# Placing chunk 0's first products between the steps of the last two attention pairs

## The edit

Chunk 0's tokens get split parts of their own (`x0_s`), made after pair 12's step, and TensorE issues the four product halves of blocks f = 0 and f = 1 between the steps of pairs 14 and 15; blocks 2 to 7 follow after the last values. w2 is loaded, cast and subtracted in four column blocks of 512 x 256 in place of four row blocks: blocks 0 and 1 after the steps of pairs 13 and 14, blocks 2 and 3 during chunk 0's products. The last pair's `take_means` (ScalarE) and `combine` (VectorE) go in between chunk 0's first steps. The load of the gate weights `wg`, whose place `x0_s` takes, waits for the end of chunk 0's products. GpSimd executes a drain ahead of the last expert's scatters.

```diff
--- before.py
+++ after.py
@@ -92,6 +92,8 @@
     PIECE = D
     NP1 = KD * F // PIECE
     W2 = KD * F
+    W2_Q = KD
+    W2_W = F // W2_Q
     HK = KF // 2
     NHALF = 2 * KF
     CAP = C
@@ -139,11 +141,13 @@
     half_qk = at("half_qk", [P, 2, SD, 2], F32, TMP + 2560)
     half_v = at("half_v", [HD, 2, 2, D2], F32, TMP + 4864)
     pl = [at(f"pl{b}", [P, NW, QW], F32, (TMP + 6912, FIX)[b]) for b in range(2)]
-    pd = [at(f"pd{b}", [P, ND, SD], F32, (TMP + 9440, FIX + 2528)[b]) for b in range(2)]
-
-    W3_AT = (TMP + 11168, FIX + 4256, FO + 2 * 9216 + 4608, FO + 3 * 9216 + 4608)
+    pd = [at(f"pd{b}", [P, ND, SD], F32, (TMP + 9440, FIX + 2304)[b]) for b in range(2)]
+
+    W3_AT = (TMP + 11168, FIX + 4032, FO + 2 * 9216 + 4608, FO + 3 * 9216 + 4608)
     w3_s = [at(f"w3_s{b}", [P, 2, HK, P], F32R, W3_AT[b]) for b in range(4)]
     w3_r = [at(f"w3_r{b}", [P, HK, P], F32, W3_AT[b] + 2048) for b in range(4)]
+
+    x0_s = at("x0_s", [P, 2, KD, C], F32R, FIX + 4032)
     up = at("up", [P, SD], F32, TMP + 15264)
 
     offset, below, above = (at(name, [P, KW], F32, TMP + 4864 + 160 * n) for n, name in enumerate(("offset", "below", "above")))
@@ -246,7 +250,7 @@
         s_w3hi, s_w3lo0, s_w3lo = sem("s_w3hi"), sem("s_w3lo0"), sem("s_w3lo")
         s_half = sem("s_half")
         s_offset, s_band, s_plzero = sem("s_offset"), sem("s_band"), sem("s_plzero")
-        s_w2raw = [sem(f"s_w2raw{k}") for k in range(KD)]
+        s_w2raw = [sem(f"s_w2raw{q}") for q in range(W2_Q)]
         s_w2hi, s_w2lo = sem("s_w2hi"), sem("s_w2lo")
         s_foldhi, s_foldfree = sem("s_foldhi"), sem("s_foldfree")
 
@@ -394,6 +398,13 @@
             load_half(2, 1, 1)
             load_w1(0, 0)
             load_w1(0, 1)
+
+            w2_r = w_r[:, W2:W2 + KD * F].rearrange("p (k f) -> p k f", k=KD)
+
+            def load_w2(q):
+                cols = slice(W2_W * q, W2_W * (q + 1))
+                sp.dma_start(w2_r[:, :, cols], w2[:, cols].rearrange("(k p) f -> p k f", p=P)).then_inc(s_w2raw[q], 16)
+
             with sp.Fori(1, KD) as j:
                 for b in range(2):
                     i = 2 * j + b
@@ -411,11 +422,9 @@
                 next_v(i, i % 2)
                 if i in (PAIRS - 3, PAIRS - 2):
                     sp.wait_ge(s_half, NHALF)
-                    for k in range(KD // 2 * (i - PAIRS + 3), KD // 2 * (i - PAIRS + 4)):
-                        sp.dma_start(w_r[:, W2 + F * k:W2 + F * (k + 1)], w2[P * k:P * (k + 1), :]
-                                     ).then_inc(s_w2raw[k], 16)
-            sp.wait_ge(s_pvl, PAIRS)
-            sp.wait_ge(s_vm, PAIRS + 1)
+                    for q in range(2 * (i - PAIRS + 3), 2 * (i - PAIRS + 4)):
+                        load_w2(q)
+            sp.wait_ge(s_ab, KF + 1)
 
             sp.dma_start(wg[:], wgt.partition_broadcast(P)).then_inc(s_wg, 16)
             sp.dma_start(wg_d[:], wg_rows.rearrange("(k p) e -> p k e", p=P)).then_inc(s_wg, 16)
@@ -651,6 +660,7 @@
                 next_gather(e + 2)
                 next_scatter(e)
             next_scatter(E_ - 2)
+            po.drain()
             for m in range(M3):
                 scatter(E_ - 1, m)
 
@@ -798,27 +808,50 @@
             with pe.Fori(0, KF - 2) as j:
                 for b in range(2):
                     pair(2 * j + b, b, j)
-            for i in range(2 * KF - 4, PAIRS):
-                pair(i, i % 2, i // 2, ahead=min(2, PAIRS - 1 - i), fold=False)
-
-
-            pe.wait_ge(s_wlo, NP1)
-            pe.wait_ge(s_w2lo, KD)
+            for i in range(2 * KF - 4, PAIRS - 2):
+                pair(i, i % 2, i // 2, fold=False)
+
+            def product_half(c, f, w, xs):
+                for k in range(KD):
+                    if f == 0 and w == 0:
+                        pe.wait_ge(s_x, c * KD + k + 1)
+                    for n, (s, r) in enumerate(PARTS):
+                        col = (w * KD + k) * F + f * P
+                        mm = nc.tensor.matmul(ps[:, 2 * (f % 2) + w, 0:C], w_s[:, s, col:col + P], xs[:, r, k, :],
+                                              start=(k == 0 and n == 0), stop=(k == KD - 1 and n == 2))
+                if w == 1:
+                    mm.then_inc(s_ab, 1)
 
             def products(c):
 
                 for f in range(KF):
                     pe.wait_ge(s_abfree, c * KF + f + 1)
                     for w in range(2):
-                        for k in range(KD):
-                            if f == 0 and w == 0:
-                                pe.wait_ge(s_x, c * KD + k + 1)
-                            for n, (s, r) in enumerate(PARTS):
-                                col = (w * KD + k) * F + f * P
-                                mm = nc.tensor.matmul(ps[:, 2 * (f % 2) + w, 0:C], w_s[:, s, col:col + P],
-                                                      x_s[:, r, k, :], start=(k == 0 and n == 0),
-                                                      stop=(k == KD - 1 and n == 2))
-                    mm.then_inc(s_ab, 1)
+                        product_half(c, f, w, x_s)
+
+
+            i = PAIRS - 2
+            pe.wait_ge(s_wlo, NP1)
+            pe.wait_ge(s_masked, PAIRS + 1)
+            product_half(0, 0, 0, x0_s)
+            values_local(i, 0, i // 2)
+            transposes(i + 1, 1, (0,))
+            pe.wait_ge(s_foldfree, KF)
+            pe.wait_ge(s_w2lo, 1)
+            product_half(0, 0, 1, x0_s)
+            values_means(i, 0)
+            transposes(i + 1, 1, (1, 2))
+            pe.wait_ge(s_dexp, PAIRS + 1)
+            product_half(0, 1, 0, x0_s)
+            values_local(i + 1, 1, i // 2)
+            values_means(i + 1, 1)
+            pe.wait_ge(s_ptfree, NG * PAIRS + NG)
+            product_half(0, 1, 1, x0_s)
+            for f in range(2, KF):
+                pe.wait_ge(s_abfree, f + 1)
+                pe.wait_ge(s_w2lo, f * P // W2_W + 1)
+                for w in range(2):
+                    product_half(0, f, w, x0_s)
 
             def x2_tile(f, m):
                 for n, (s, r) in enumerate(PARTS):
@@ -839,7 +872,8 @@
                                  start=False, stop=True).then_inc(s_rank, 1)
 
             def chunk(c, ranked=True, first=False):
-                products(c)
+                if not first:
+                    products(c)
                 if first:
                     pe.wait_ge(s_olfree, PAIRS + 1)
                     pe.wait_ge(s_odfree, PAIRS + 1)
@@ -1034,10 +1068,10 @@
             nc.scalar.sem_inc(s_odfree, 1)
 
 
-            def chunk_hi(c):
+            def chunk_hi(c, xs=x_s):
                 act.wait_ge(s_ab, c * KF + 1)
                 for k in range(KD):
-                    copy(x_s[:, HI, k:k + 1], x_t[:, k:k + 1, bass.ds(c * C, C)]).then_inc(s_xhi, 1)
+                    copy(xs[:, HI, k:k + 1], x_t[:, k:k + 1, bass.ds(c * C, C)]).then_inc(s_xhi, 1)
 
             def exp_local(i, b):
                 act.wait_ge(s_lmax, i + 1)
@@ -1076,10 +1110,13 @@
                 cols = bass.ds(i * PIECE, PIECE)
                 copy(w_s[:, HI, cols], w_r[:, cols]).then_inc(s_whi, 1)
 
-            def w2_hi(k):
-                act.wait_ge(s_w2raw[k], 16)
-                cols = slice(W2 + F * k, W2 + F * (k + 1))
-                copy(w_s[:, HI, cols], w_r[:, cols]).then_inc(s_w2hi, 1)
+            def w2_part(t, part, q):
+                whole = t[:, part, W2:] if part is not None else t[:, W2:]
+                return whole.rearrange("p (k f) -> p k f", k=KD)[:, :, W2_W * q:W2_W * (q + 1)]
+
+            def w2_hi(q):
+                act.wait_ge(s_w2raw[q], 16)
+                copy(w2_part(w_s, HI, q), w2_part(w_r, None, q)).then_inc(s_w2hi, 1)
 
             def pair(i, b, n, ahead=2, w3=True, piece=False, fold=True):
                 if ahead == 2:
@@ -1119,17 +1156,14 @@
             with act.Fori(0, NP1 // 2) as j:
                 for b in range(2):
                     pair(2 * j + b, b, j, piece=True)
+            nc.scalar.sem_inc(s_ab, 1)
             for i in range(NP1, PAIRS - 1):
-                if i >= PAIRS - 3:
-                    for k in range(2):
-                        w2_hi(2 * (i - PAIRS + 3) + k)
                 pair(i, i % 2, i // 2, ahead=min(2, PAIRS - 1 - i), w3=i + 5 < NHALF, fold=i + 4 < NHALF)
-
-            nc.scalar.sem_inc(s_ab, 1)
-            act.wait_ge(s_pvl, PAIRS - 1)
-            chunk_hi(0)
-            take_means(PAIRS - 1)
-
+                if i == PAIRS - 4:
+                    act.wait_ge(s_half, NHALF)
+                    chunk_hi(0, x0_s)
+                if i > PAIRS - 4:
+                    w2_hi(i - PAIRS + 3)
 
             def copy_a(c, f):
                 act.wait_ge(s_ab, c * KF + f + 2)
@@ -1162,8 +1196,12 @@
             def chunk(c, gated=True, last=False, first=False):
                 for f in range(KF):
                     copy_a(c, f)
+                    if first and f == 0:
+                        take_means(PAIRS - 1)
                     if f:
                         product_hi(c, f - 1)
```

(44 more changed lines are left out.)

## The program it belongs to

```python
# attention, q k v: (4, 8, 576, 64), factor 4
q_d, k_d, v_d = means of 4 neighbouring rows of q, k, v
out_d   = softmax(scale * q_d @ k_d.T) @ v_d
mask    = abs(pos[:, None] - pos[None, :]) < 4
out     = repeat(out_d, 4) + softmax(where(mask, scale * q @ k.T, -1e9)) @ v
x       = out.transpose(0, 2, 1, 3).reshape(2304, 512)
# gated product, w1 w2: (512, 1024), w3: (1024, 1024), w_out: (1024, 512)
a = x @ w1
b = x @ w2
x2 = ((a * b) @ w3) @ w_out
# experts, w_gate: (512, 8), w1: (8, 512, 1024), w2: (8, 1024, 512)
logits = x2 @ w_gate
e      = argmax(logits)
out    = softmax(logits)[e] * (maximum(x2 @ w1[e], 0) @ w2[e])
```

## The kernel as it stood

| | |
|---|---|
| median of 3 runs | 726.81 us (726.71 to 728.81) |
| profiled execution | 728.08 us |
| its span | 726.3 us |
| its mean granted TensorE clock | 0.976 |
| TensorE busy | 689.8 us (95%) |
| VectorE busy | 399.8 us (55%) |
| ScalarE busy | 271.3 us (37%) |
| GpSimd busy | 168.4 us (23%) |
| TensorE's share of the chain that ended last | 85% |

### Profiler output for the unedited kernel

How to read it: one execution, slowest core, us unless ns; L and a number is a source line. 1 busy time by engine, 2 the same in 40 slices (tenths; PEclk the granted TensorE clock), 3 DMA queues, 4 the chain that set the end, 5 groups by cost and what they waited for, 6 DMA issues and landing times.

```text
span 726.3 us, 16237 instructions
## 1 busy us (share of the span) xinstructions
PE 689.8 (95%) x6093; PEld 618.6 (85%) x6094; DVE 399.8 (55%) x952; ACT 271.3 (37%) x600; POOL 168.4 (23%) x181
## 2 busy tenths in 40 slices
PE   5999999889999999999999999889999999999993
PEld 3777777689899899899998997779989999989882
DVE  6667776552237457377276487333647556356250
ACT  5455655621221213112112213324446555456220
POOL 3777776240000100100100103021321330321101
PEclk9999999979999999999999999799999999999997
DMA  9977876830010020300100800107466567365300
GB/s 269 230 212 231 226 193 178 223 126 1 1 45 1 10 34 0 40 4 0 44 0 0 259 18 29 45 15 276 132 224 233 164 228 241 116 240 187 115 16 23
DMA packets 44953, 84.00 MB, mean 116 GB/s; under 512 B 10830, under 2 KB 19024, under 8 KB 44784
## 3 DMA queue, kind: packets, MB, share of 16 engines
q1 hardware_dynamic: 40416, 72.26, 33.3%
q0 software_dynamic: 4496, 11.18, 4.8%
HBM read 73.83 MB, written 11.18 MB: 117 GB/s over the span
## 4 chain that ended last, share of the span: by engine, by line
PE 85%; DMA 5%; DVE 4%; issue 2%; POOL 1%; ACT 1%; SPq 0%; DVEq 0%; POOLq 0%
PE ps L818 28%; PE ps L891 14%; PE ps L899 14%; PE ps L825 12%; PE ps L686 6%; PE ps L749 3%; DMA xg<-x_rows,entry_g 2%; PE ps L711 2%; PE ps L728 2%; PE ps L701 1%; PE ps L732 1%; DVE w_s L1275 1%; PE ps L883 1%; PE ps L761 1%; DMA entry_g<-expert_lists 1%
## 5 line engine op out<-in xcount | busy, mean ns | idle before, releaser
L818 PE MATMUL ps<-x_s,w_s 128*128 128x384 f32 x1152 | 202.6, 336 | 2.2 <-DVE x_s L1275 2.2
L818 PEld LDWEIGHTS ps<-x_s,w_s 128*128 128x128 f32 x1152 | 201.6, 189 | 3.0 <-issue 2.6
L891 PE MATMUL ps<-x_s,w_s 128*128 128x256 f32 (+3 forms) x864 | 122.2, 302 | 1.9 <-DVE w_s L1275 1.0
L891 PEld LDWEIGHTS ps<-x_s,w_s 128*128 128x128 f32 x864 | 120.4, 192 | 3.4 <-issue 1.4
L899 PE MATMUL ps<-w_s,h_s 128*128 128x512 f32 x504 | 116.8, 391 | 0.0
L899 PEld LDWEIGHTS ps<-w_s,h_s 128*128 128x128 f32 x504 | 93.9, 188 | 19.1
L825 PE MATMUL ps<-w3o_s,h_s 128*128 128x512 f32 x432 | 102.1, 395 | 0.0
L825 PEld LDWEIGHTS ps<-w3o_s,h_s 128*128 128x128 f32 x432 | 81.2, 190 | 16.5
L1420 DVE TENSOR_TENSOR p_sb<-a_sb,ps 128x384 f32<-128x384 f32 x48 | 26.6, 554 | 117.7 <-ACT a_sb L1136 115.4
L1427 DVE CUSTOM_DVE_ANT_0 junk<-x_sb,wg 128x512 f32<-128x512 f32 x128 | 88.2, 689 | 4.1 <-DVE logits L1427 1.3
L595 POOL DMA_INDIRECT expert_lists<-entry,slot x18 | 20.6, 1145 | 294.3 <-DVE slot L1463 290.7
(11 more groups left out here) (141 smaller groups left out, 661.4 us busy)
## 6 DMA issues: line engine op xcount, KB each, us to landing
e_raw<-in_ew SPq DMA_DIRECT2D x16, 2048.0 KB, 8.3
qk_b<-in_qk SPq DMA_DIRECT2D x16, 582.0 KB, 4.4
v_b<-in_v SPq DMA_DIRECT2D x16, 288.0 KB
x_rows<-x_sb SPq DMA_DIRECT2D x18, 256.0 KB, 4.5
w_r<-in_w3t SPq DMA_DIRECT2D x16, 256.0 KB, 3.0
vw_b<-in_vwin SPq DMA_DIRECT2D x16, 240.0 KB, 3.5
vw_b<-in_vwin SPq DMA_DIRECT2D x16, 192.0 KB, 4.0
w_r<-in_wo SPq DMA_DIRECT2D x8, 256.0 KB, 5.9
```

Source lines behind the costliest of these rows:

```text
L818: mm = nc.tensor.matmul(ps[:, 2 * (f % 2) + w, 0:C], w_s[:, s, col:col + P], x_s[:, r, k, :], start=(k == 0 and n == 0), stop=(k == KD - 1 ...
L891: mm = nc.tensor.matmul(ps[:, f % 2, 0:width], w_s[:, s, k * FF + f * P:k * FF + (f + 1) * P], x_s[:, r, k, c0:c0 + width], start=(k == 0 ...
```

## Forecast, written ahead of the run

TensorE was taken as the bound before and after: some 6 us of idle time filled plus some 3.5 us of half-clock time avoided, against 1 to 2 us of queued steps and another stall, giving 718.6 us, range 715.8 to 725.0.

## On the chip

Run time went down by 1.6%.

Over 20 executions each, the changed kernel took 716.89 us in the median and the kernel before 727.2 us. The ratio is 0.9844, 95% interval [0.9827, 0.986]: 1.6% faster, 11.3 us of 727.2.

A forecast was written before the change was run, and what follows sets the result against it.

The forecast's parts named there:

- That TensorE waits between the last scores and chunk 0's products: Before chunk 0's products, TensorE waits 1.64 us for VectorE's combine and 2.20 us for the last splits; early product halves fill this.
- Idle time filled: Around pairs 14 and 15 and chunk 0's first products, TensorE's idle time is filled with product halves: some 6 us gained.
- half-clock time avoided: In the same stretch, TensorE spends less time at a clock of 0.50: some 3.5 us gained.
- my count: Full-clock timeline: first half in the wait before 140.84, pairs' steps and three halves to near 152.6, blocks 2 to 7 to 177.6.
- the tolls of 1 to 2 us: Set against the gain: VectorE and ScalarE steps queued behind chunk 0's split, and another stall during the loads; 1 to 2 us.
- the 5.5 put down: The pairs' steps left after 140.84 would take about 5.5 us at full clock, having taken 10 at half.
- The case that I set out for a low clock of the old length: If the clock still falls at 142 and stays low until 155.5, the gain is about 3 us, 724 us.
- That the clock was back after 3.7 us of products: Before the change, the clock stands at 0.50 from 142 and is full near 155.6, after 3.7 us of chunk 0's products.
- GpSimd's drain, taken as nothing: GpSimd's added drain ahead of the last expert's scatters was taken to have no effect on the time.
- That the late load of the gate weights could stall chunk 1: Part of the strongest way to slower, with late w2 and pair 15 loads and a low clock: about 730 us; slower 0.04.

## Review

### Why the time came out inside the forecast, and which steps did not hold

**The main cause.** The change saves 11.3 us (ratio 0.9844 [0.9827, 0.986]) in two places of about equal size. Some 5 us come in the stretch where chunk 0's product halves now stand between the steps of pairs 14 and 15: from pair 14's scores to chunk 0's second product, 60.03 us became 55.38, and 54.23 with the drain taken out. There two waits for VectorE, 3.84 us, are gone, and the time at half clock fell from 13.7 to 6.8 us in both traces; why it fell is open. Some 5 us come from GpSimd's drain ahead of the last scatters: the time between GpSimd's last instruction and the end went from 9.73 to 4.47 us; with the drain taken out of the changed kernel it was 9.66, and with the drain alone added to the kernel before it was 4.63. That each part is worth about 5 us rests on the traces, one of each kernel. The median times don't divide the gain: without the drain the changed kernel took 717.2 us, and the kernel before with the drain alone 719.1, beside 726.8, so 9.6 and 7.7 us, which is more than the whole of 11.3.

**That TensorE waits between the last scores and chunk 0's products, and that product halves can fill the waits: it fits, but the filling is shown only in part.** The waits of 1.64 us for VectorE's combine and 2.20 us for the last split are gone. With the same halves moved behind the last pair, and all else as in the changed kernel, the stretch took 60.66 us and the kernel 719.9 us, what the kernel before takes with the drain alone (719.1). So the place between the steps pays. But in that trace the two waits were gone as well, while the clock stood at 0.50 for 20.5 us. The kernel before with a drain far ahead of the end also had 20.5 us at 0.50, and its two waits shrank to 0.35 and 1.62 us. Half clock seems to take the place of these waits, and whether they would have come back at full clock, with the halves behind the pair, no run shows.

**Idle time filled, put at some 6 us, and half-clock time avoided, put at some 3.5 us: too large, and the second is the term that failed.** The rows before bear their sum of 9.5 us but not the split: the two waits for VectorE are 3.84 us, and half of the time at 0.50 without a wait is 5.75. Measured, waits fell from 5.68 to 2.71 us, so 3.0 us were filled (4.2 in the execution without the drain). The clock's cost went from 5.75 to 3.4 us, 2.3 us. I had counted those 5.75 us as gone and worked out the new stretch with the clock full all through; but one wait that no engine explains remains, 2.71 us in the trace of after, 1.51 without the drain, and a spell of 6.8 us at 0.50 follows it. By my count the second product would start 177.6 - 126.95 = 50.65 us after pair 14's scores, with the tolls of 1 to 2 us 52; it started 55.38 us after them. The surplus of the wait (2.71 against 1.84) and the 3.4 us that the spell costs make 4.3 of the 4.7 us between 50.65 and 55.38. Behind it the count held: from the start of the first early half to the second product it gives 38.9 us (138.7 to 177.6), and 39.5 were measured (139.80 to 179.29). One term of it was read wrongly and came near all the same: the last pairs' steps took 8.8 us before, partly at full clock, and not 10 at half, and they take 5.0 us now in place of the 5.5 put down. The case that I set out for a low clock of the old length gave a gain of 3 us; the truth lay between it and the sum.

**That the clock was back after 3.7 us of products: a true reading of the profile before, but not what brings it back each time.** In the changed kernel it was back at 137.2, before the first product at 139.8, during attention's short matmuls; with the halves moved behind the pair it stayed at 0.50 for 20.5 us though TensorE had no wait in its last 19 us and more. In both traces with the halves in between it lasted 6.8 us; in the three with the old order it lasted 13.7, 13.7 and 20.5, so its length is not fixed by the code. The Trainium skill, page "TensorE: Matmul & The Clock Gate", section "Terms", puts the penalty of throttled time at that time times the share of pulses left out; the traces agree to within 1.4 us once waits inside the spell are left out, since with the waits and half of the busy time at 0.50 taken off, 47.9 to 49.3 us remain in all six. Why one execution comes back after 6.8 us in the pairs' steps and another does not was not found. Nor is it shown that the early halves shortened the spell: in the trace of the changed kernel it was over before the first of them began.

**GpSimd's drain, taken as nothing: wrong, and it was about half of the gain.** I looked at the drain as an instruction with a price and not at what stands behind the last scatter. The profile before had it: its last line of work ends at 716.57 of 726.3 us, and the data had landed 3.7 us after the issue. The drain stands where GpSimd waits 16.9 us for the last expert's results, a wait that is no longer than it was, and the end is 5.1 to 5.3 us shorter. Placed before the gathers of expert 1, it shortened the end by 2.1 us in one trace, and the time by no amount clear of noise (724.8 us beside 726.8).

**The number was near by luck: two errors partly cancel.** The stretch gave some 5 us and not 8; the end gave 5 and not 0.

**That the late load of the gate weights could stall chunk 1: it did not.** Issued at 179.5 in place of 148.6, it landed 6.9 us later, and the products of all chunks show 0.0 us of idle time.

### What to carry to other kernels

Look at what lies between the last instruction of the last engine and the span's end. Where GpSimd has issued many indirect transfers and has slack shortly before its last ones, a drain there can shorten the end: here it took some 5 us off, at no cost that the trace shows, with 16.9 us of slack. What is done in those 5 us is not shown. Where an engine waits in a chain of short dependent steps, try independent work between those steps in program order: here that paid, and the same work ready as soon but behind them gave nothing. And when a stretch has both waits and a half clock, count both in the new one too: a forecast at full clock throughout is the best case. Take such a spell's length from more than one trace: here one code had 13.7, 13.7 and 20.5 us.

### What the runs showed of the hardware that was not expected

- The time behind GpSimd's last instruction was longer the more indirect transfers it had issued since its last drain: 9.73 and 9.66 us behind its last instruction with no drain, 7.6 us with one ahead of 45 transfers, 4.18, 4.47 and 4.63 us with one ahead of the last three, one trace each. No engine shows it as work, and the chain that ended last doesn't name it.
- While loads filled the DMA queues (a mean share of 0.99 from 126 to 138 us before the change, 0.87 after it), TensorE stopped once in every trace, for 1.5 to 2.7 us, with "issue" as the only reason, in pair 15's scores in five of the six traces and in pair 12's values in that of the changed kernel. A low clock of 6.8 to 20.5 us began each time, from shortly before the stop's end to 6.6 us after it; that one causes the other was not tested.
